# Late masks by two engines, and the start-up's rounding of w_in moved from a transfer to ScalarE

## The diff under test

The mask is laid down by matmuls up to double 10, and by the two engines from double 11. Double 0's maximum and its scaling are done in two halves, and the exponentials of the first half wait for that half alone. ScalarE rounds all eight pieces of w_in from the raw copy; the casting transfer is gone. GpSimd takes three low parts of the first half, VectorE the fourth. In the ramp, the scores of double 4 come before the values of double 2 on TensorE, and VectorE's order changes with them.

```diff
-        MASK_FROM = 7
+        MASK_FROM = 11
 # TensorE
-                pe.wait_ge(in_hi_loaded, 16)
+                pe.wait_ge(split_hi_in, KT)
 ...
-                pe.wait_ge(split_lo_in, KT)
+                pe.wait_ge(split_lo_in, KT - 1)
+                pe.wait_ge(split_lo_late, 1)
 ...
             transposes(2)
+            scores(4)
             values(2)
-            scores(4)
 # ScalarE, exponentials
-                act.wait_ge(bias_done, n + 1)
+                if n:
+                    act.wait_ge(bias_done, n + 1)
+                else:
+                    act.wait_ge(bias_first, 1)
                 for i in [*range(4, HEADS), *range(4)]:
+                    if n == 0 and i == 0:
+                        act.wait_ge(bias_done, 1)
 # ScalarE, ramp
             x_high(1)
-            split_in(4)
-            split_in(5)
+            for i in range(KT):
+                split_in(i)
             x_high(2)
-            split_in(6)
-            split_in(7)
-
-            act.wait_ge(negmax_done, 5)
+            for i in range(KT, N_PIECES):
+                split_in(i)
+
+            act.wait_ge(negmax_done, 4)
 # VectorE
+            def first_maximum():
+
+                dve.wait_ge(score_done, 1)
+                for k, h in enumerate((1, 0)):
+                    of = slice(4 * h, 4 * h + 4)
+                    vec.tensor_reduce(out=negmax[:, 0, of], in_=score[:, h, :].rearrange("p (i n) -> p i n", n=P),
+                                      op=ALU.max, axis=AX.X, negate=True).then_inc(first_negmax, 1)
+                    dve.wait_ge(first_negmax, k + 1)
+                    last = vec.tensor_scalar(bias[:, 0, of], negmax[:, 0, of], SCALE, None, ALU.mult)
+                    if k == 0:
+                        last.then_inc(bias_first, 1)
+                last.then_inc(bias_done, 1)
 ...
-            softmax_maximum(0)
+            first_maximum()
 ...
             reciprocals(2)
+            copy_transposed(1)
             x_low(0)
-            copy_transposed(1)
             copy_transposed(2)
             x_low(1)
+            softmax_maximum(4)
             x_low(2)
-            softmax_maximum(4)
+            in_low(KT - 1)
 # GpSimd
-                pool.wait_ge(in_loaded, 16)
-                pool.wait_ge(in_hi_loaded, 16)
+                pool.wait_ge(split_hi_in, i + 1)
 ...
-            pool.wait_ge(qk_rest, 16)
-            pl.dma_start(win[0][:, :, 0:F // 2], w_in_t[:, :, 0:F // 2]).then_inc(in_hi_loaded, 16)
             normalise(1)
             normalise(2)
-            for i in range(4):
+            for i in range(KT - 1):
                 in_low(i)
```

More of the change, by code:

```diff
@@ L197, in program @@
         split_hi_in = sem("split_hi_in")
-        in_hi_loaded = sem("in_hi_loaded")
         out_hi_loaded = [sem(f"out_hi_loaded{i}") for i in range(2)]
@@ L208, in program @@
         negmax_done = sem("negmax_done")
+        first_negmax = sem("first_negmax")
+        bias_first = sem("bias_first")
         bias_done = sem("bias_done")
@@ L427, in _ @@
                 if n == RAMP - 1:
-                    sp.wait_ge(split_lo_in, KT)
-                    sp.wait_ge(split_lo_late, KT)
+                    sp.wait_ge(split_lo_in, KT - 1)
+                    sp.wait_ge(split_lo_late, KT + 1)
                     sp.dma_start(raw_out_b, w_out_t[:, OUT_A:FT, :]).then_inc(out_loaded[1], 16)
@@ L601, in up @@
                     if c == 0 and f == KT:
-                        pe.wait_ge(split_lo_late, KT)
+                        pe.wait_ge(split_lo_late, KT + 1)
                     if f >= 3:
@@ L814, in split_in @@
             def split_in(i):
-                act.wait_ge(in_late[i // 2 - KT // 2], 16)
+                act.wait_ge(in_late[i // 2 - KT // 2] if i >= KT else in_loaded, 16)
                 nc.scalar.activation(in_piece(win[0], i), in_piece(raw_in, i), ACT.Copy).then_inc(split_hi_in, 1)
@@ L1017, in softmax_maximum @@
                     return
-                dve.wait_ge(negmax_done, n + 1)
+                dve.wait_ge(negmax_done, n)
                 vec.tensor_scalar(bias[:, n % RING, :], negmax[:, n % RING, :], SCALE, None, ALU.mult
                                   ).then_inc(bias_done, 1)
+            def first_maximum():
[9 more added lines that the diff above has]
+                last.then_inc(bias_done, 1)
             def reciprocals(n):
@@ L1059, in in_low @@
             def in_low(i):
-                dve.wait_ge(split_hi_in, i - KT + 1)
+                dve.wait_ge(split_hi_in, i + 1)
                 vec.tensor_tensor(in_piece(win[1], i), in_piece(raw_in, i), in_piece(win[0], i).bitcast(F32),
@@ L1397, in carries @@
                 save_carry(c, FT - 1)
-            w_in_t = w_in.rearrange("(t p) n -> p t n", p=P)
             w_out_t = w_out.rearrange("(t p) n -> p t n", p=P)
-            pool.wait_ge(qk_rest, 16)
-            pl.dma_start(win[0][:, :, 0:F // 2], w_in_t[:, :, 0:F // 2]).then_inc(in_hi_loaded, 16)
             normalise(1)
             normalise(2)
-            for i in range(4):
+            for i in range(KT - 1):
                 in_low(i)
```

## What the kernel has to compute

```python
mask = (rel >= 0) & (rel < 64)                 # rel = query position - key position
scores = np.where(mask, scale * q @ k.T, -1e9)
x = softmax(scores) @ v                        # 8 heads of 64, joined to 512 columns
h = np.maximum(x @ w_in, 0)                    # 512 -> 1024
gate = sigmoid(conv3(h, conv_w))               # three taps along the sequence
x = (h * gate) @ w_out                         # 1024 -> 512
u, v = split(np.maximum(x @ w_in2, 0))
x = (u * (w_spatial @ layernorm(v) + b_spatial)) @ w_out2
```

## Baseline

| | |
|---|---|
| median of 3 runs | 489.0 us (488.82 to 489.4) |
| profiled execution, its own time | 489.7 us |
| its span | 487.9 us |
| PE, DVE, ACT, POOL busy | 479.4, 276.0, 252.6, 85.5 us |
| PE busy, 24.6 to 30.6 us | 5.74 of 6.00 us |
| PE and DVE busy, 30.6 to 61 us | 29.68 and 30.02 of 30.40 us |
| PE busy, 61 to 75 us | 12.72 of 14.00 us |
| PE busy, 75 to 220 us | all |

### One profiled run, no edit

The page is one execution under the profiler, slowest core; times in us unless marked ns, Lnnn a source line. Parts: engine busy times, 40 slices in busy tenths (PEclk is TensorE's granted clock), DMA queues, the critical chain, the costliest instruction groups (busy, mean ns, idle before and its releaser), DMA issues.

```text
span 487.9 us, 9344 instructions
## 1 busy us (share of the span) xinstructions
PE 479.4 (98%) x3762; PEld 431.1 (88%) x3762; DVE 276.0 (57%) x502; ACT 252.6 (52%) x662; POOL 85.5 (18%) x150
## 2 busy tenths in 40 slices
PE   9899989999999999999999999999999999999997
PEld 5699888888888888888899999989998999999997
DVE  4699974987659865894389365732063404441130
ACT  3887755884478654982187383253214521262112
POOL 2743132312314132222020120010000100010000
PEclk9999999999999999999999999999999999999999
DMA  8993351013401221014000600002000110002002
GB/s 316 385 393 114 110 171 50 0 44 130 134 0 29 85 83 43 1 44 174 22 3 0 209 0 1 1 0 99 2 0 1 48 50 1 0 9 92 0 1 98
DMA packets 15327, 35.91 MB, mean 74 GB/s; under 512 B 1458, under 2 KB 1714, under 8 KB 15284
## 3 DMA queue, kind: packets, MB, share of 16 engines
q1 hardware_dynamic: 13700, 32.17, 18.8%
q0 software_dynamic: 1584, 3.15, 2.0%
HBM read 30.59 MB, written 4.72 MB: 72 GB/s over the span
## 4 chain that ended last, share of the span: by engine, by line
PE 89%; DVE 8%; ACT 1%; issue 1%; DVEq 0%; ACTq 0%
PE dense L479 45%; PE pt_ps L479 11%; PE score L479 11%; PE pt_ps L737 6%; PE score L737 6%; PE dense L562 4%; PE pt_ps L536 3%; PE score L522 3%; DVE tmp L1092 2%; ACT vp L793 1%; DVE negmax L1013 1%; DVE prob_t L1056 1%; DVE tmp L1106 1%; DVE wr L1069 1%; DVE ar L1077 1%
## 5 line engine op out<-in xcount | busy, mean ns | idle before, releaser
L479 PE MATMUL dense<-xr,wr 128*128 128x512 f32 (+3 forms) x480 | 100.7, 370 | 0.0
L479 PE MATMUL dense<-ar,wr 128*128 128x512 f32 (+2 forms) x456 | 100.2, 374 | 0.1
L479 PEld LDWEIGHTS dense<-xr,wr 128*128 128x128 f32 x480 | 87.1, 188 | 12.7 <-DVE wr L1062 0.3
L479 PEld LDWEIGHTS dense<-ar,wr 128*128 128x128 f32 x456 | 82.2, 188 | 11.6 <-DVE wr L1069 0.6
L1092 DVE SCALAR_TENSOR_TENSOR tmp<-tmp,taps 128x512 f32<-128x512 f32 (+2 forms) x80 | 56.7, 708 | 22.1 <-ACT tmp L845 20.7
L479 PE MATMUL dense<-wr,xr 128*128 128x512 f32 x216 | 49.7, 390 | 0.0
L793 ACT ACTIVATE vp<-score,bias 128x128 f32<-128x128 f32 x128 | 45.0, 383 | 7.5 <-DVE bias L1019 6.9
L479 PEld LDWEIGHTS dense<-wr,xr 128*128 128x128 f32 x216 | 40.4, 188 | 8.2
L1357 POOL TENSOR_TENSOR vp<-vp,recip 128x1024 f32<-128x1024 f32 x15 | 29.0, 1934 | 92.7 <-DVE recip L1028 92.7
L837 ACT ACTIVATE tmp<-dense 128x512 f32<-128x512 f32 (+2 forms) x40 | 22.0, 550 | 29.8 <-PE dense L479 29.8
L970 ACT ACTIVATE ar<-vp 128x576 fp32r<-128x576 f32 x16 | 11.0, 686 | 50.1 <-DVE vp L1295 50.1
(11 more groups left out here) (133 smaller groups left out, 705.4 us busy)
## 6 DMA issues: line engine op xcount, KB each, us to landing
vp<-v_rows SPq DMA_DIRECT2D x32, 256.0 KB, 4.0
qk<-qk_steps SPq DMA_DIRECT2D x8, 768.0 KB, 4.4
out_t<-vp SPq DMA_DIRECT2D x15, 288.0 KB, 2.1
qk<-qk_steps SPq DMA_DIRECT2D x5, 512.0 KB, 5.7
qk<-w_in SPq DMA_DIRECT2D x1, 2048.0 KB, 7.8
x2keep<-w_out SPq DMA_DIRECT2D x1, 1280.0 KB, 15.1
wr<-w_out POOLq DMA_DIRECT2D x1, 1280.0 KB, 12.0
vp<-w_spatial_t SPq DMA_DIRECT2D x1, 1152.0 KB
```

Source lines behind the costliest of these rows:

```text
L479: last = mm(dst, stationary(a, t), moving(c, t), start=(t == 0 and n == 0), stop=(t == of - 1 and n == 2))
```

## On the chip

Run time stayed within half a per cent, up by 0.24%.

The changed kernel takes 490.76 us (median of 22 executions, 487.93 to 491.23) against 489.06 us before (22 executions, 488.36 to 489.80): 1.0024 times the time, 95% interval 1.0016 to 1.0032. Half a microsecond had been expected to be won; instead the medians differ by 1.70 us the other way, and the means by 1.14 us, since five executions were shorter.

The account below looks back on a forecast made before the run. From 72 us TensorE hardly idles, so only reaching that point earlier, or TensorE's own added work, counts. Terms 1.0 + 0.3 - 0.85 win about 0.45 us: 488.5 us predicted, range 487.6 to 489.4 us.

Parts of the forecast that it names:

- the dropped casting transfer and the low part moved from GpSimd to VectorE: In the start-up, both were counted as nothing, since what ended last had waited for neither.
- VectorE sets the pace from 30 to 61 us: The stretch from 30 to 61 us was taken as VectorE-paced, with the start-up giving it nearly nothing.
- The first maximum: At the start of the chain, halving the 1.24 us reduction starts the exponentials about 0.5 us earlier.
- a second short scaling: At the halved first maximum, an added scaling taken off half the 1.24 us reduction, leaving about 0.5 us.
- ScalarE's roundings: Four more roundings of w_in on ScalarE cost about 2.3 us and fill idle times of 1.00 and 0.87 us.
- about where they were: After 2.3 - 1.87 - 0.5, the fifth double's exponentials and the first convolution step behind them hardly move.
- The way to a slower time that the forecast named: Eight roundings overrun ScalarE's idle time, holding the fifth double's exponentials some 0.9 us: about 489.5 us; slower by over 0.2%: 0.13.
- The start-up as a whole: Halved maximum and roundings together give nearly nothing to the VectorE-paced stretch from 30 to 61 us.
- The masks: Mask matmuls for doubles 7 to 10 on TensorE: 1.0 + 0.3 - 0.85, about 0.45 us won.
- the two masks that only lose: Doubles 9 and 10 showed no wait on TensorE, so mask matmuls cost each 0.21 us net.
- the gain around doubles 7 and 8: TensorE's 0.50 us wait for VectorE's mask goes at each, with some 0.3 us of knock-on delay.

## Looking back

### Why the prediction was wrong

The main cause of the measured outcome: the change leaves TensorE idle for 1.72 us in the first tile of the first layer, and behind that wait its granted clock falls to 0.50 (1.2 GHz) from about 26.5 to 33 us. By their mean clock of 0.993, as in the profiled one, this came in 17 of 22 executions. With seven extra matmuls put into that wait and nothing else changed, the clock stayed at 1.00 and the kernel took 488.08 us, not 490.76 us: the fall costs 2.68 us, and without it the change wins 0.9 us (ratio 0.9984, 0.9974 to 0.9993). A like wait built into the kernel before (1.90 us, a low part worked out three times) took it from 488.98 to 490.84 us, with the clock down in six of ten executions.

- **The step that failed.** The forecast counted as nothing "the dropped casting transfer and the low part moved from GpSimd to VectorE", because in the kernel before nothing that ended last had waited for either. But TensorE needs all four low parts of w_in's first half (the values less their rounded high parts) in the middle of the first tile, and the margin there was 1.15 us: GpSimd's fourth was done at 24.51 us, TensorE came to it at 25.66 us. The change uses it up from both sides. TensorE begins the tile 1.83 us earlier (22.78 against 24.61 us): the first exponentials begin 0.95 us earlier, and the new order puts the scores of double 4 (a double is a block of 128 queries) into 0.94 us in which TensorE had waited. The last low part comes 1.05 us later (25.56 us): without the casting transfer GpSimd has to wait for ScalarE's roundings and ends its three at 25.02 us, and VectorE's ends 0.54 us behind them. 1.83 + 1.05 - 1.15 makes 1.73 us, and 1.72 us is the wait. With the old order of scores back the wait was still 0.83 us, so the order is about half of it.
- **The clock was left out.** Even with the wait seen, the forecast's own view that VectorE sets the pace from 30 to 61 us would have priced its 1.72 us as off the path. In the kernel before with the built-in wait, executions whose clock stayed took 488.9 to 489.8 us (mean 489.40 against 488.96 us), so the wait by itself is nearly that cheap. What is not cheap is what follows: about 3.4 us of full-speed work is lost, and VectorE, short of input, idles 1.50 and 1.60 us at 29 and 34 us. The Trainium skill, "TensorE: Matmul & The Clock Gate", Part 1, says that TensorE's clock is gated by how busy it has lately been and has the levels 1.2 and 2.4 GHz; the trace agrees, with 0.50 right behind the idle stretch. The same part of the Trainium skill says that the moment at which the clock rises under sustained matmuls varies from run to run. The runs here show such a variation of the fall: it came in 17 of 22 executions.
- **The first maximum: mechanism right, size low.** Taken in two halves, it was to start the first exponentials about 0.5 us earlier. Half the reduction took 0.70 us where the whole took 1.24 us, and the first exponentials began at 7.70 us, not 8.65 us. The scores were done 0.19 us earlier in this execution, which leaves 0.76 us where the forecast had 0.5 us. The forecast took off a second short scaling, but the first exponentials do not wait for it.
- **ScalarE's roundings: price right.** Four more roundings of w_in were to fit into ScalarE's idle time. Four take 2.2 us (2.3 forecast), and they filled the idle time. The scaling of double 4's maximum, which opens its exponentials, came at 25.31 us, 0.69 us earlier than before, where "about where they were" was forecast. The way to a slower time that the forecast named, roundings that run past the idle time, did not happen.
- **The start-up as a whole gives "nearly nothing": held, within the interval.** With the wait filled and the masks as before, the kernel took 488.92 us against 488.98 us (ratio 0.9991 to 1.0010). Its profiled span alone was 0.35 us shorter (medians 486.75 and 487.10 us).
- **The masks: mechanism right, size near or low.** Mask matmuls for doubles 7 to 10 were to remove TensorE's two waits of 0.50 us and win 0.45 us net. Two kernels that differ in nothing else are 0.84 us apart by their medians, 0.45 us by those of their profiled spans and 0.78 us by the traces of the part that holds the masks. The cost of the two masks that only lose was right (0.42 forecast, 0.40 by the traces); the gain around doubles 7 and 8 was 1.18 us net where the terms give 1.3 - 0.42 = 0.88 us.

With the wait filled, the parts together won 0.90 us where 0.45 us was forecast, so they went the way that was forecast; what was missing was one wait and what TensorE's clock made of it.

### What to carry to other kernels

When a change starts a chain on TensorE earlier, look up when each of its later operands comes, and what margin it had: "nothing waited for it" holds only for the old order. Work begun early only to wait can be worse than work begun late. A wait in a stretch that another engine paces is not free if the clock falls behind it, so read the granted clock of the stretch behind every new idle time, and compare TensorE's busy time: more of it for the same matmuls points at the clock. Where the wait can't be shortened, matmuls into a bank that nobody reads can hold the clock: here 1.70 us of them saved 2.68 us.

### What the runs showed of the hardware

- TensorE's clock: an idle 1.72 us was followed by a lower mean clock, 0.993, in 17 of 22 executions (and by 0.997 in one more, which took 489.85 us), 1.90 us in another kernel by 0.996 or 0.997 in six of ten, two waits of 0.83 and 0.81 us some 3 us apart by 0.997 in two of ten, and the filled wait in none of ten. For the two of ten no trace shows where the clock fell. One kernel so has two times, 488 and 491 us, and a single execution may show either.
- The subtraction of a 128x512 low part, both inputs in SBUF, took VectorE 1.54 us while GpSimd worked on the same kind of operands, and 0.68 us later with GpSimd quiet. The subtraction of the same shape just ahead of it, with one input in PSUM, took 0.68 us beside the same work of GpSimd. In the kernel with the old order the low part took 1.72 us, and each time it ended about half a microsecond behind GpSimd's last. In the kernel before with the built-in wait, GpSimd's longer work met another product of two SBUF inputs (128x1024) on VectorE, which took 2.12 us in place of 1.23 us. The Trainium skill, "SBUF — State Buffer", Terms, says that VectorE and GpSimd share a pair of ports, that an instruction holds it to its end, and that the other engine blocks fully meanwhile; the traces agree. Since GpSimd's own three came at 25.02 us, this can have stretched TensorE's wait by 0.54 us at most, and that it did is argued, not shown.
